# Softmax rows normalised on VectorE instead of GpSimd, in an attention block followed by two gated MLPs

## The edit

For the fifth and all later tiles (20 tiles, 80 subtiles) the product of a subtile's probabilities and its reciprocal moves from GpSimd's program into VectorE's, one `tensor_scalar` per subtile, in the same step as the subtile's transpose and ahead of that step's `gate` instruction. VectorE's transpose then waits for VectorE's own counter. GpSimd keeps the low parts of the probabilities and of the queries. The first four tiles are as before.

```diff
@@ GpSimd
             def normalise(a, r, k):
-                if a < BATCHED:
-                    pool.wait_ge(rinv_done, SUB * a + r + 1)
-                else:
-                    pool.wait_ge(rinv_done, SUB * BATCHED + a - BATCHED + 1 + 2 * k)
+                pool.wait_ge(rinv_done, SUB * a + r + 1)
                 nc.gpsimd.tensor_tensor(probs[:, r, :], probs[:, r, :],
                                         rinv[:, r:r + 1].to_broadcast([P, KEYS]), ALU.mult).then_inc(norm_done, 1)
...
                     if t + 1 < TILES and r < PIECES:
                         probs_low(t + 1, r, k)
-                    if t + LEAD < TILES:
-                        normalise(t + LEAD, r, k)
@@ VectorE
-            def normalise(a, r):
-                dve.wait_ge(rinv_done, SUB * a + r + 1)
+            def normalise(a, r, k=0):
+                if a < BATCHED:
+                    dve.wait_ge(rinv_done, SUB * a + r + 1)
+                else:
+                    dve.wait_ge(rinv_done, SUB * BATCHED + a - BATCHED + 1 + 2 * k)
                 nc.vector.tensor_scalar(probs[:, r, :], probs[:, r, :], rinv[:, r:r + 1], None,
                                         ALU.mult).then_inc(vector_normed, 1)
 
             def turn_probs(a, r, k):
-                dve.wait_ge(norm_done, pool_normed(a, r) + 2 * SUB * k)
+                if a < BATCHED:
+                    dve.wait_ge(norm_done, pool_normed(a, r))
+                else:
+                    dve.wait_ge(vector_normed, len(VECTOR_NORM) + SUB * (a - BATCHED) + r + 1 + 2 * SUB * k)
...
                 if n in scores_at:
                     row_max(*scores_at[n], k)
+                if n in turn_at:
+                    normalise(*turn_at[n], k)
                 if n < SLOTS:
                     gate_value(n, k)
```

## The program it belongs to

```python
kv_pool = kv.reshape(B, H // r, r, W // r, r, C).mean(axis=(2, 4))   # r = 4
k = v = kv_pool.reshape(B, -1, C) @ w_sr
s = (1 / sqrt(C)) * (q @ k.T)
a = exp(s - s.max(-1))
a /= a.sum(-1) + 1e-09
x = a @ v                                  # attention
h = x @ w_in1;  y = (h * clip(h + 3, 0, 6) / 6) @ w_out1
h = y @ w_in2
g = where(h >= 1, h, where(h <= -1, 0, (h + 1) ** 2 / 4))
out = g @ w_out2
```

## Baseline

| what | value |
|---|---|
| time, median of 3 runs | 1298.76 us |
| time of the profiled execution, and its span | 1299.34 us, 1297.6 us |
| PE busy | 1285.5 us (99%) |
| VectorE (DVE) busy | 1222.5 us (94%) |
| ScalarE (ACT) busy | 1142.5 us (88%) |
| GpSimd (POOL) busy | 414.2 us (32%) |
| L360, GpSimd, probabilities times reciprocal | 91 times, 2331 ns each, 211.3 us |
| L365, GpSimd, low part of the probabilities | 63 times, 2410 ns each, 151.8 us |
| L740, VectorE, `g_lo` | 384 times, 1429 ns each, 548.3 us |
| granted clock of TensorE | 0.997 |

### One profiled run, no edit

How to read it: one execution, slowest core, us unless ns; L and a number is a source line. 1 busy time by engine, 2 the same in 40 slices (tenths; PEclk the granted TensorE clock), 3 DMA queues, 4 the chain that set the end, 5 groups by cost and what they waited for, 6 DMA issues and landing times.

```text
span 1297.6 us, 18033 instructions
## 1 busy us (share of the span) xinstructions
PE 1285.5 (99%) x5889; PEld 1077.5 (83%) x5889; DVE 1222.5 (94%) x1172; ACT 1142.5 (88%) x1316; POOL 414.2 (32%) x194
## 2 busy tenths in 40 slices
PE   8999999999999999999999999999999999999998
PEld 8888888888888888888888888888888888888876
DVE  6899999999999999999999999999999999999898
ACT  3878998999989989899899898998998989988997
POOL 1344504415235043152351432513505325132000
PEclk8999999999999999999999999999999999999999
DMA  9112031120320302203203022031130220210001
GB/s 338 22 17 49 9 65 28 38 58 9 65 53 12 65 21 43 57 8 65 49 16 65 16 49 57 8 65 44 21 65 11 54 57 1 58 40 19 9 9 17
DMA packets 117733, 56.67 MB, mean 44 GB/s; under 512 B 102848, under 2 KB 104000, under 8 KB 117440
## 3 DMA queue, kind: packets, MB, share of 16 engines
q1 hardware_dynamic: 116640, 56.07, 18.7%
q10 hardware_dynamic: 1056, 0.13, 0.1%
HBM read 16.84 MB, written 6.29 MB: 18 GB/s over the span
## 4 chain that ended last, share of the span: by engine, by line
PE 94%; DVE 4%; ACT 1%; DMA 0%; issue 0%; POOL 0%; SPq 0%; ACTq 0%
PE ps L1072 39%; PE ps L1040 39%; PE ps L919 7%; PE ps L932 7%; DVE g_lo L740 1%; DVE gate L734 1%; PE ps L975 1%; PE ps L983 1%; DMA kv_sb<-in_kv 0%; PE ps L991 0%; DVE gate L729 0%; DVE negmax L642 0%; ACT gate L490 0%; PE ps L963 0%; DVE probs L655 0%
## 5 line engine op out<-in xcount | busy, mean ns | idle before, releaser
L740 DVE TENSOR_TENSOR g_lo<-gate,g_hi 128x1024 fp32r<-128x1024 f32 x384 | 548.3, 1429 | 1.9 <-ACT g_hi L504 1.9
L734 DVE SCALAR_TENSOR_TENSOR gate<-gate,ps 128x1024 f32<-128x1024 f32 x384 | 463.8, 1208 | 10.2 <-ACT gate L498 9.4
L504 ACT ACTIVATE g_hi<-gate 128x1024 fp32r<-128x1024 f32 x384 | 401.7, 1048 | 2.8 <-DVE gate L734 2.7
L365 POOL TENSOR_TENSOR pt_lo<-pt,pt_hi 128x1024 fp32r<-128x1024 f32 x63 | 151.8, 2410 | 614.0 <-ACT pt_hi L446 614.0
L1072 PE MATMUL ps<-g_hi,w_hi 128*128 128x512 f32 x768 | 301.1, 392 | 0.8 <-DVE out_sb L747 0.8
L1072 PE MATMUL ps<-g_hi,w_lo 128*128 128x512 f32 x768 | 299.4, 390 | 0.0
L1072 PE MATMUL ps<-g_lo,w_hi 128*128 128x512 f32 x768 | 296.5, 390 | 0.6 <-DVE g_lo L740 0.6
L490 ACT ACTIVATE gate<-ps 128x1024 f32<-128x1024 f32 x192 | 197.0, 1026 | 56.3 <-PE ps L1040 56.2
L488 ACT ACTIVATE gate<-ps 128x1024 f32<-128x1024 f32 x192 | 195.7, 1021 | 53.5 <-PE ps L1040 52.3
L360 POOL TENSOR_TENSOR probs<-probs,rinv 128x768 f32<-128x768 f32 x91 | 211.3, 2331 | 77.3 <-DVE rinv L651 77.2
L498 ACT ACTIVATE gate<-gate 128x1024 f32<-128x1024 f32 x187 | 198.6, 1062 | 5.9
(11 more groups left out here) (85 smaller groups left out, 1426.8 us busy)
## 6 DMA issues: line engine op xcount, KB each, us to landing
pt<-turned_p SPq DMA_DIRECT2D x336, 96.0 KB, 2.2
out<-out_sb SPq DMA_DIRECT2D x94, 64.0 KB, 1.8
kv_sb<-in_kv SPq DMA_DIRECT2D x11, 512.0 KB, 8.1
q_in<-in_q SPq DMA_DIRECT2D x88, 64.0 KB, 2.2
w_raw<-in_moe_w_in SPq DMA_DIRECT2D x2, 1024.0 KB, 13.1
kv_sb<-in_kv SPq DMA_DIRECT2D x2, 256.0 KB, 12.2
out_sb<-in_q SPq DMA_DIRECT2D x1, 256.0 KB, 12.7
q_in<-in_q SPq DMA_DIRECT2D x1, 256.0 KB, 13.1
```

The lines of the kernel that those rows point to most:

```text
L365: nc.gpsimd.tensor_tensor(piece(pt_lo, g), piece(pt, g), piece(pt_hi, g).bitcast(F32), ALU.subtract).then_inc(pt_lo_done, 1)
L504: nc.scalar.activation(g_hi[:, n % RING, :], gate[:, n % RING, :], ACT.Copy).then_inc(g_hi_done, 1)
L734: nc.vector.scalar_tensor_tensor(out=gate[:, n % RING, :], in0=gate[:, n % RING, :], scalar=6.0 if mlp == 1 else 1.0, in1=hidden, op0=ALU. ...
L740: nc.vector.tensor_tensor(g_lo[:, n % RING, :], gate[:, n % RING, :], g_hi[:, n % RING, :].bitcast(F32), ALU.subtract).then_inc(g_lo_done, 1)
```

## On the chip

Run time went up by 2.6%.

The kernel with the change took 1332.32 us (median, 1331.72 to 1332.40) against 1298.76 us: the ratio is 1.0256, with a 95% interval of 1.0245 to 1.0268. That is 33.6 us, or 1.68 us for each of the 20 changed tiles. The forecast of 1299.2 us was wrong.

A forecast was written before the change was run, and what follows sets the result against it. TensorE was taken to set the pace. VectorE's 49 us of products less 37 us of saved stretching, about 12 us net, fitted its idle time, so the time stayed at 1299.2 us, range 1296.5 to 1304 us.

The forecast's parts named there:

- 0.6 us a tile, inside the 1.7 us of idle time: VectorE: about 12 us net more work over 20 tiles, fitting its idle time in a tile of about 52 us.
- the 128 us that the prediction read: Window in the kernel's middle: TensorE busy for all 128.00 us, VectorE busy for 123.74 us and idle for 4.26 us.
- 37 us come back: VectorE's `g_lo`: about 83 us of stretching by GpSimd shrinks with GpSimd's busy time, by 186/414 or 45%.
- 617 ns: Median of VectorE's five existing products; the 80 added ones then take about 49 us, 2.5 us a tile.
- can itself be held up by GpSimd: A new VectorE product may wait for GpSimd, as the longest of the five, 1084 ns, suggests.
- The way to the other side: Little `g_lo` stretching goes: VectorE's 2.5 us more a tile exceed 1.7 us slack by 0.8, about 1315 us; slower: 0.24.

## Looking back

### Why the prediction was wrong

**The main cause.** The change puts VectorE products into a stretch of each tile in which VectorE had no time to spare: from the `gate` instruction in the second transpose's step to the next tile's first row maximum, 12.49 us with 0.18 us of slack before the change. The products of the third and fourth subtile lie in it. With only these two on VectorE, and GpSimd keeping the first two, the kernel took 1332.26 us, as much as with all four (1332.32 us). That the two agree so closely has two parts that cancel: with all four, the second product delays the first `gate` of the stretch by 0.43 us, and the third then waits 0.40 us less for GpSimd. Of the 33.6 us lost, about 10 us are not VectorE's work but a wait: the third product is held up by GpSimd's subtraction of the queries' low part (1.12 us instead of 0.60 us). With that subtraction cut from 512 columns to 8 the kernel took 1322.25 us. The rest is the time of the products themselves. TensorE's one wait for VectorE in a tile, 0.5 us for `gate`, lies in this stretch. Outside it TensorE still runs without gaps (busy for 16.00 of 16 us from 616 to 632 us), so what it loses in the stretch it cannot make up.

**The step that failed: "0.6 us a tile, inside the 1.7 us of idle time".** The prediction took VectorE's idle time as one sum over the tile, set the added work against it and concluded that it fits. The size of the sum was not what failed. VectorE's busy time rose by 29.8 us (1222.5 to 1252.3 us), 1.5 us a tile; that is more than the 0.6 us, but still within the idle time of 1.7 us (2.0 us over 1000 us; the 128 us that the prediction read are not a whole number of tiles). What failed is that this idle time could be used. Three quarters of it, 1.04 and 0.47 us, lie ahead of the third and fourth row maximum, where VectorE waits for TensorE's scores, and only 0.18 us in the stretch that got the work; after the change the two pauses are still there, to the hundredth. Two extra products a tile added ahead of these row maxima to the kernel before cost nothing (1298.80 us); the same two added at the transposes took it to 1370.74 us.

**"37 us come back" from fewer collisions.** The prediction expected that VectorE's `g_lo` (the subtraction for an MLP block's low part) would be held up less with less work on GpSimd. The mechanism was right, the size was not, and it did not decide the outcome. `g_lo` went from 1429 to 1371 ns, 22 us in 384 instructions: most collisions were with GpSimd's low parts of the probabilities, which stayed, and not with the products that left. Nor would more have helped. With those low parts cut away, `g_lo` went to 1203 ns and the changed kernel stayed at 1332.74 us; the same cut left the kernel before at 1298.61 us.

**"617 ns" for a product.** The median was right (611 ns). The prediction saw that a product "can itself be held up by GpSimd", but left it out of the sum; it was the third of the four, in 19 of the 20 changed tiles, and without it the kernel took 10 us less.

**The way to the other side.** The prediction's rival named the kind of cause, a stretch in which VectorE has no slack, and gave 1315 us. It looked at the 16 us with most GpSimd work, from 616 to 632 us, in which VectorE was busy throughout. The first 10 us of them lie ahead of the stretch that counts, and part of their busy time was hold-ups; the last 6 us are the first half of that stretch. A slice of 16 us can't tell the two apart. The rival also still set the new work against the idle time of the whole tile, and so came out at half of the loss.

**The order of the instructions.** With the product behind the `gate` instruction the kernel took 1338.98 us, more and not less, so the loss doesn't come from the product standing ahead of `gate`. TensorE does wait for `gate` in both orders, 0.5 us a tile in the changed kernel and 0.7 us here.

**What stays open.** The two extra products at the transposes cost 3.6 us a tile on average: 3.0 us in tiles with a granted clock of 1.00, and 4.0 to 4.3 us in the 11 tiles with 0.97. Why the clock fell in some tiles and not in others is open. So is 0.3 us of the 2.0 us a tile that were lost with the product behind `gate`. The cut of GpSimd's low parts of the probabilities left the time as it was, but in part because the third product's wait then grew; that hold-ups ahead of the stretch never count is not shown. No arrangement was tried that moves other VectorE work out of the run, or that puts GpSimd's low part of the queries elsewhere in the tile with all its columns.

### What to carry to other kernels

Idle time of an engine is worth something only where it lies. Before work is moved to an engine that is 94% busy, list its instructions over one period, mark every wait, and add up the slack between the wait ahead of the new work and the next one behind it. Then ask, for each new instruction, which GpSimd instruction runs at that moment: here a collision inside the run without slack was paid in full (0.52 us a tile, 10 us in all), while 2.8 us of collisions a tile ahead of it could be cut without a gain.

### What the runs showed of the hardware

An instruction of VectorE on SBUF can wait for a GpSimd instruction that is already running until that one has ended. A product of 8 keys took 0.22 us alone, and 1.13 us when it started 0.19 us after a GpSimd subtraction of 1.29 us; it ended 0.03 us after it. A `g_lo` (VectorE's subtraction for the low part) that waited took most of its time afterwards: 1.22 us became 2.22 us, and it ended 1.09 us after GpSimd's instruction. Not every instruction waits: a transpose of VectorE from SBUF to SBUF that started 0.16 us after a GpSimd subtraction of 2.40 us took 0.98 us, against 0.96 to 0.97 us with GpSimd idle.

The page "SBUF — State Buffer" of the Trainium skill, section "Who interferes with whom", states this as a lock: a VectorE instruction with two SBUF inputs and a GpSimd instruction that reads SBUF exclude each other, and so do a `tensor_scalar` that uses both of VectorE's ports and a GpSimd instruction; the one that comes second blocks for the whole of the other. The trace agrees for `g_lo` and for the product, by the numbers above, and also in that `gate`, with one input in PSUM, was not held up (1.20 us at 629.90 us, beside GpSimd's 1.29 us). It agrees the other way round too: with the product behind `gate`, a GpSimd subtraction that started during a `g_lo` took 2.90 us instead of 2.41 us.

The page "Perfetto Trace Analysis" of the Trainium skill, section "Optimizing Scalar/DVE Operations", warns that moving work between GpSimd and VectorE might not help, as they share a read port. Here it cost 2.6%. Cutting the one GpSimd instruction that held up a product in the stretch without slack gave back 10 of the 33.6 us, so most of the loss stayed without that collision.
